# Pooled attention and Mish FFN: VectorE's order in a tile, and the engine that copies x out

**Profiler page.** One profiled execution on the slowest core, in us unless ns is written; L12 is line 12 of the kernel. 1 busy time (PEld: TensorE's weight loads), 2 busy tenths in 40 slices (PEclk: granted clock), 3 DMA queues, 4 the chain that ended last, 5 costly groups with the idle time before them and its releaser, 6 DMA issues.

```text
span 877.9 us, 19365 instructions
## 1 busy us (share of the span) xinstructions
PE 852.1 (97%) x7406; PEld 610.4 (70%) x7406; DVE 454.1 (52%) x976; ACT 473.4 (54%) x1245; POOL 396.9 (45%) x484
## 2 busy tenths in 40 slices
PE   5899999999999999999999999999999999999998
PEld 3566656666666665555556688888888888888996
DVE  2777877778777877888783433311121112111210
ACT  4889988998899988888883421220012001200121
POOL 1889988898888988898784000000000000000000
PEclk8999999999999999999999999999999999999999
DMA  7922231222313232122100500010001000100011
GB/s 155 254 56 75 64 83 42 69 69 71 82 30 83 59 80 61 51 64 48 28 3 1 192 1 1 1 48 1 1 1 48 1 1 1 48 1 1 1 49 25
DMA packets 92315, 42.67 MB, mean 49 GB/s; under 512 B 77632, under 2 KB 83776, under 8 KB 92224
## 3 DMA queue, kind: packets, MB, share of 16 engines
q1 hardware_dynamic: 90576, 40.55, 17.7%
q10 hardware_dynamic: 1648, 0.89, 0.5%
HBM read 36.70 MB, written 4.72 MB: 47 GB/s over the span
## 4 chain that ended last, share of the span: by engine, by line
PE 91%; DVE 2%; ACT 2%; POOL 2%; issue 1%; DMA 1%; SPq 0%; ACTq 0%; POOLq 0%; DVEq 0%
PE o_ps L626 17%; PE s_ps L518 16%; PE ring L561 8%; PE s_ps L650 8%; PE s_ps L651 7%; PE s_ps L652 7%; PE ring L672 5%; PE ring L673 5%; PE ring L671 5%; PE ring L572 3%; PE o_ps L672 2%; PE o_ps L671 2%; PE o_ps L673 2%; PE ring L566 1%; ACT probs L718 1%
## 5 line engine op out<-in xcount | busy, mean ns | idle before, releaser
L464 POOL TENSOR_TENSOR probs<-probs,factor 128x1152 f32<-128x1152 f32 x144 | 303.6, 2108 | 11.3
L718 ACT ACTIVATE probs<-s_ps,neg_max 128x576 f32<-128x576 f32 x288 | 211.8, 744 | 41.5 <-DVE neg_max L831 39.0
L831 DVE TENSOR_REDUCE neg_max<-s_ps 128x1 f32<-128x576 f32 x288 | 205.4, 752 | 13.1 <-PE s_ps L518 11.6
L518 PE MATMUL s_ps<-kT,qT 64*128 64x288 f32 (+1 forms) x1280 | 187.5, 430 | 7.5 <-ACT probs L718 6.5
L773 ACT ACTIVATE t_sb<-s_ps 128x1024 f32<-128x1024 f32 x36 | 36.9, 1026 | 252.9 <-PE s_ps L652 252.9
L626 PE MATMUL o_ps<-pT,v 128*64 128x320 f32 (+1 forms) x1152 | 170.8, 418 | 2.5 <-ACT pT L734 2.1
L882 DVE CAST g_hi<-t_sb 128x1024 fp32r<-128x1024 f32 x36 | 25.0, 694 | 264.1 <-PE ring L673 261.7
L561 PEld LDWEIGHTS ring<-ident,probs 64*128 64x128 f32 x2304 | 109.5, 138 | 64.5 <-issue 60.6
L849 DVE COPY pT<-ring 128x512 f32<-128x512 f32 x144 | 99.5, 691 | 88.7 <-PE ring L561 87.2
L734 ACT ACTIVATE pT<-ring 128x512 f32<-128x512 f32 (+1 forms) x288 | 126.4, 440 | 27.8 <-PE ring L561 24.2
L626 PEld LDWEIGHTS o_ps<-pT,v 128*64 128x64 f32 x1152 | 70.6, 136 | 87.2 <-ACT pT L734 56.8
(11 more groups left out here) (56 smaller groups left out, 945.8 us busy)
## 6 DMA issues: line engine op xcount, KB each, us to landing
v<-in_v_dram SPq DMA_DIRECT2D x32, 288.0 KB, 3.9
q_raw<-in_q_dram SPq DMA_DIRECT2D x15, 512.0 KB, 3.5
k_raw<-in_k_dram SPq DMA_DIRECT2D x62, 80.0 KB, 2.5
w_in_raw<-in_moe_w_in_dram SPq DMA_DIRECT2D x8, 512.0 KB, 8.1
w_out_raw<-in_moe_w_out_dram SPq DMA_DIRECT2D x8, 512.0 KB, 5.8
out_dram<-o_sb SPq DMA_DIRECT2D x16, 256.0 KB, 2.3
k_raw<-in_k_dram SPq DMA_DIRECT2D x62, 64.0 KB, 2.5
q_tail<-in_q_dram SPq DMA_DIRECT2D x30, 32.0 KB, 3.3
```

What stands on the lines that cost most here:

```text
L464: pool.tensor_tensor(pieces, pieces, by, ALU.mult).then_inc(p_ready, 1)
L518: last = pe.matmul(dst, qT[p % 2][rows, q_cols(g, n)], kT[p % 2][rows, k_cols(g, half, j)], start=True, stop=True)
L718: act.activation(probs[r % N_P][:].rearrange("p (a c) -> p a c", a=2)[:, :, j * PW:(j + 1) * PW], scores_of(j), ACT.Exp, bias=neg_max[:, r ...
L831: dve.reduce_max(neg_max[:, r % N_S, j:j + 1], scores_of(j), axis=AX.XY, negate=True).then_inc(max_done, 1)
```

**Timings so far.**

| | before |
|---|---|
| time, median of 3 runs | 880.12 us (879.2 to 880.88) |
| the profiled execution's own time | 880.2 us |
| its span in the trace | 877.9 us |
| TensorE busy | 852.1 us (97%) |
| ScalarE busy | 473.4 us (54%) |
| VectorE busy | 454.1 us (52%) |
| GpSimd busy | 396.9 us (45%) |
| copy of the second bank on VectorE (L849), x144 | 99.5 us, 691 ns each; idle before it 88.7 us |
| maxima on VectorE (L831), x288 | 205.4 us, 752 ns each; idle before them 13.1 us |
| exponentials on ScalarE (L718), x288 | 211.8 us, 744 ns each; idle before them 41.5 us |
| score matmuls on TensorE (L518), x1280 | 187.5 us, 430 ns each; idle before them 7.5 us |

**Reference program.**

```python
q_pool = q.reshape(B, H, S // 2, 2, D).mean(axis=3)            # B=4, H=8, S=1152, D=64
scores = np.matmul(q_pool, k.transpose(0, 1, 3, 2)) / np.sqrt(D)
attn = np.exp(scores - np.max(scores, axis=-1, keepdims=True))
attn = attn / (np.sum(attn, axis=-1, keepdims=True) + 1e-09)
attn_out = np.matmul(attn, v)
x = attn_out.transpose(0, 2, 1, 3).reshape(B * S // 2, H * D)  # 2304 x 512
h = x @ w_in                                                   # w_in: 512 x 2048
sp = np.where(h > 20.0, h, np.log1p(np.exp(np.minimum(h, 20.0))))
out = (h * np.tanh(sp)) @ w_out                                # w_out: 2048 x 512
```

**Patch.** VectorE takes the sum and reciprocal of the tile two steps back ahead of its copy of the second bank. The function that copies x out of `o_ps` moves from ScalarE to VectorE, between the reciprocal and the copy of the second bank. ScalarE's rounding of the second weights waits for the last copy of x.

```diff
--- before.py
+++ after.py
@@ -733,20 +733,11 @@
                     wait_pT_free(act, r)
                 act.activation(turned_to(r, j), turned_from(r, j), ACT.Copy).then_inc(kept_act, 1)
 
-            def keep_x(u):
-                b, g = divmod(u // 2, HP)
-                act.wait_ge(pv_done, 2 * visits_through(u))
-                c0 = b * MAIN + u % 2 * 2 * PART
-                last = act.activation(xT[:, g, c0:c0 + 2 * PART], o_ps[:, 0:2 * PART], ACT.Copy)
-                if u % 2 == 1:
-                    c0 = TAIL0 + b * TAIL
-                    last = act.activation(xT[:, g, c0:c0 + TAIL], o_ps[:, 2 * PART:width(u)], ACT.Copy)
-                last.then_inc(x_done, 1)
-
             def w_in_hi_part(n):
                 act.activation(w_in_hi[n][:], w_in_raw[:, n], ACT.Copy).then_inc(w_in_hi_done, 1)
 
             def w_out_hi_part(n):
+                act.wait_ge(x_done, UNITS)
                 act.wait_ge(w_out_loaded[n], 16)
                 act.activation(w_out_hi[n][:], w_out_raw[n][:], ACT.Copy).then_inc(w_out_hi_done, 1)
 
@@ -798,9 +789,6 @@
                 if step < N_TILES:
                     exps(step, 0)
                     exps(step, 1)
-                for u, j in visits(step):
-                    if j == len(VISITS[u % 2]) - 1:
-                        keep_x(u)
                 if 0 <= step - LAG < N_TILES:
                     keep_turned(step - LAG, 0)
                 if step < N_TILES:
@@ -848,6 +836,16 @@
                 wait_pT_free(dve, r)
                 dve.tensor_copy(turned_to(r, 1), turned_from(r, 1)).then_inc(kept_dve, 1)
 
+            def keep_x(u):
+                b, g = divmod(u // 2, HP)
+                dve.wait_ge(pv_done, 2 * visits_through(u))
+                c0 = b * MAIN + u % 2 * 2 * PART
+                last = dve.tensor_copy(xT[:, g, c0:c0 + 2 * PART], o_ps[:, 0:2 * PART])
+                if u % 2 == 1:
+                    c0 = TAIL0 + b * TAIL
+                    last = dve.tensor_copy(xT[:, g, c0:c0 + TAIL], o_ps[:, 2 * PART:width(u)])
+                last.then_inc(x_done, 1)
+
             def w_in_lo_part(n):
                 dve.wait_ge(w_in_hi_done, w_in_parts(n))
                 dve.tensor_tensor(w_in_lo[:, n], w_in_raw[:, n], w_in_hi[n][:].bitcast(F32),
@@ -901,10 +899,13 @@
                     max_piece(step, 0)
                     max_piece(step, 1)
                     max_tile(step)
+                if 0 <= step - SUM_LAG < N_TILES:
+                    sum_tile(step - SUM_LAG)
+                for u, j in visits(step):
+                    if j == len(VISITS[u % 2]) - 1:
+                        keep_x(u)
                 if 0 <= step - LAG < N_TILES:
                     keep_turned(step - LAG)
-                if 0 <= step - SUM_LAG < N_TILES:
-                    sum_tile(step - SUM_LAG)
                 if step == MISH_AT:
                     split_g(0)
```

**After the run.** New time over old: 1.0109, so slower.

The kernel became slower: 889.72 us (887.8 to 890.35) against 879.66 us, a ratio of 1.0109 with a 95% interval of 1.0089 to 1.0129. The profiled execution took 890.35 us, with a span of 888.5 us against 877.9 us before.

A forecast was written before the change was run, and what follows sets the result against it. The prediction took TensorE's own work in the attention stage as the floor, with 11 to 16 us of real waits on the loop of scores, maxima and exponentials. Recovering 5 to 6 us gave 874.8 us, range 868.5 to 879.2.

The forecast's parts named there:

- GpSimd's factor: Attention stage: the earlier sum and reciprocal also release GpSimd's factor earlier, but off the path; no gain counted.
- The gain that was forecast: Attention stage: half to two fifths of 11 to 16 us of real TensorE-side waits recovered, 5 to 6 us.
- The wait for the transposes: VectorE's 56.3 us wait in 88 tiles fits sum and reciprocal; next maximum can start some 0.27 us earlier.
- The move of x: Takes 15.9 us from ScalarE; on VectorE 0.36 and 0.15 us per copy, nearly all inside the transposes' wait.
- The way to a slower kernel that was named: VectorE copies the second bank late, 0.15 us in two steps per pair over 32 units: 885 us; slower 0.08.

**Why the prediction was wrong.**

The forecast was 874.8 us, faster; measured were 889.72 us, slower.

**The main cause.** The earlier reciprocal lets GpSimd begin its 2.11 us multiplication of the probabilities before VectorE comes to a subtraction with two inputs in SBUF. The subtraction then stands still until the multiplication is over. There are twenty such subtractions, 128x256 each; in sum they grew from 12.5 to 33.2 us (those of x from 405 to 2002 ns each on average). Eighteen of them started inside a long GpSimd instruction, and each of these ended 0.28 us after it. They stand ahead of a step's maxima, for which exponentials and the next scores wait. With the old order restored in only the 20 steps ahead of a subtraction, and all else as changed, the kernel took 874.16 us. With the reorder alone, and x left on ScalarE, it took 890.9 us. With the whole change, but the subtractions left out and a reduction with one input in their place, it took 868.18 us: 21.5 us less than the change, for 25.0 us (33.2 less 8.2) of standstill taken away.

The Trainium skill, page "SBUF — State Buffer", section "Who interferes with whom", states this: a VectorE instruction with two SBUF inputs contends with a GpSimd instruction that reads SBUF, and the one that comes second stands until the first has finished; a `tensor_reduce` on trn2 does not contend. The runs agree: a subtraction that started 0.17 us behind the multiplication took 2.22 us and not 0.41 us, the reductions in its place 407 to 410 ns.

**The step that failed.** The prediction said that GpSimd's factor comes earlier but is off the path, and so put that at nothing. GpSimd's result did not set the time: between 100 and 420 us TensorE's weight loads waited 14.3 us for it after the change, and 13.7 us in the kernel with the old order in 20 steps, which is 15.6 us faster. But GpSimd's start moved to where it collides with VectorE, and VectorE's maxima are on the path. The prediction took the durations of untouched instructions as given; the 20.7 us by which the subtractions grew are in none of the terms of its sum. The kernel before already held the warning, one shape with durations (min/median/max, in ns) far apart:

```profile
L870 DVE TENSOR_TENSOR w_in_lo<-w_in_raw,w_in_hi x12: 404/406/2117, 349.8 to 422.9; 128x256 fp32r<-128x256 f32 x12
```

Four of the twelve took 0.73 to 2.12 us, the others 0.40 to 0.41 us.

**The gain that was forecast was there in part.** It was put at 5 to 6 us: half to two fifths of the waits along maxima, exponentials and scores. With the old order in the 20 steps, which takes away most of the collisions, the kernel gained 5.7 us (879.86 to 874.16 us). That the two agree is partly luck, for the waits that the forecast was worked out from (14.3 us of the weight loads and 3.3 us of TensorE between 100 and 420 us, behind 23.9 us of ScalarE for the maxima) came in good part from subtractions that stood still already. In the kernel before, from 345 to 420 us, where the `w_in` subtractions run:

```profile
ACT probs L718 <- DVE neg_max L831: 9.8, 12, 2.5
...
PEld s_ps L518 <- ACT probs L718: 8.2, 18, 1.6
...
PE s_ps L518 <- ACT probs L718: 3.3, 4, 1.4
```

That is all of TensorE's own wait and over half of that of the weight loads. From 100 to 345 us, where no subtraction runs, the change brought the wait of the weight loads from 6.1 to 4.1 us, and the stretch from the first x copy to the first subtraction from 294.7 to 291.6 us. The wait for the transposes did have room for the sum and the reciprocal: between 100 and 420 us it fell from 56.3 to 37.7 us with the reorder alone, and to 30.8 us with the x copies in it too.

**The move of x was a small term.** Alone it took 878.78 us against 879.86 us, a ratio of 0.9981 (0.9969 to 0.9992), so 1.1 us. The forecast took 15.9 us from ScalarE, the sum of the copies' durations; ScalarE's busy time fell by 8.6 us only (473.4 to 464.8 us), since it started the next instruction while a copy was still under way (a copy of 0.38 us at 249.77 us, the next instruction at 250.03 us). The copies on VectorE took 406 and 214 ns, where 0.36 and 0.15 us had been estimated.

**The way to a slower kernel that was named was not the one.** The prediction named a late copy of the second bank, with VectorE held in order behind GpSimd's weighing and the last product of a unit, and 885 us. But VectorE still waited for the transposes 72 times between 100 and 420 us, and the stretch without subtractions became faster. With the reorder alone, where VectorE has no x copies and waits for no product, the loss was there in full (890.9 us).

**What to carry to other kernels.**

When a change lets GpSimd start earlier, look at what VectorE runs in the time that GpSimd now fills: an instruction with two SBUF inputs there can take GpSimd's time on top of its own, even if the change never touched it. In a trace, look for one shape with durations far apart (here 0.41 us and up to 2.27 us); the busy time holds the standstill, and no wait is listed for it. Here it was enough for a gain to hold back GpSimd's release in the 20 of 144 steps in question, though three subtractions were still caught.

**What the runs showed of the hardware.**

The standstill is counted as work: VectorE's busy time rose by 36.0 us, from 454.1 to 490.1 us, of which only 16.4 us are the x copies (13.0 + 3.4 us), and the idle time listed before the subtractions is 0.0 us. GpSimd is held up in turn when the subtraction comes first: in the kernel before, its product of 128x2 elements took 0.30 us all 16 times that it started 0.16 us into a subtraction, and 0.19 to 0.21 us else.

VectorE's copies of x from PSUM were not held up by GpSimd's multiplication. With x on VectorE and the sum behind the copy, 45 of the 48 copies ran beside one and took 412 to 425 and 212 to 215 ns. In the kernel after, where 3 did, they took 403 to 425 and 213 to 216 ns. The 48 copies of the former (ns, min/median/max):

```profile
L843 DVE COPY xT<-o_ps x32: 412/420/425, 54.9 to 489.9; 128x256 f32<-128x256 f32 x32
L846 DVE COPY xT<-o_ps x16: 212/214/215, 68.3 to 490.3; 128x64 f32<-128x64 f32 x16
```
